# Attention of a fused attention and MLP kernel: five runs on TensorE per pair of heads instead of seven, in another order of scores

**Trace summary.** One profiled execution on the slowest core, in us unless ns is written; L12 is line 12 of the kernel. 1 busy time (PEld: TensorE's weight loads), 2 busy tenths in 40 slices (PEclk: granted clock), 3 DMA queues, 4 the chain that ended last, 5 costly groups with the idle time before them and its releaser, 6 DMA issues.

```text
span 766.7 us, 12726 instructions
## 1 busy us (share of the span) xinstructions
PE 759.0 (99%) x4650; PEld 630.2 (82%) x4650; DVE 333.2 (43%) x656; ACT 242.4 (32%) x616; POOL 208.8 (27%) x170
## 2 busy tenths in 40 slices
PE   8999999999999999999999999999999999999998
PEld 4666666698989889898989999888888888888898
DVE  5677788845545464554573314221230221222030
ACT  6777788833232323232205222200210120020020
POOL 1344455633434343444450197000000000000000
PEclk9999999999999999999999999999999999999999
DMA  7566666330000000000044000000000100100010
GB/s 230 194 194 194 207 197 195 127 110 0 1 0 0 0 0 0 0 0 0 0 164 165 1 0 2 0 1 27 27 0 0 55 0 0 55 0 0 0 56 29
DMA packets 26740, 42.78 MB, mean 56 GB/s; under 512 B 3664, under 2 KB 15952, under 8 KB 26192
## 3 DMA queue, kind: packets, MB, share of 16 engines
q1 hardware_dynamic: 26704, 42.29, 16.8%
HBM read 37.49 MB, written 4.79 MB: 55 GB/s over the span
## 4 chain that ended last, share of the span: by engine, by line
PE 95%; DMA 3%; SPq 0%; DVE 0%; issue 0%; ACT 0%; DVEq 0%; ACTq 0%
PE PS L400 78%; PE PS L460 6%; PE PS L428 6%; PE PS L475 2%; PE PS L490 2%; DMA SPREAD<-inverse 2%; DMA inverse<-PT 1%; PE PS L591 1%; DMA QR<-in_qT 1%; PE PS L594 0%; SPq L323 0%; DVE XU L722 0%; ACT PT L932 0%; DVE NMAX L675 0%; SPq L334 0%
## 5 line engine op out<-in xcount | busy, mean ns | idle before, releaser
L1026 ACT ACTIVATE HH<-PS 128x512 fp32r<-128x512 f32 (+1 forms) x60 | 33.3, 555 | 245.1 <-PE PS L400 245.1
L400 PE MATMUL PS<-UL,C_HI 128*128 128x512 f32 (+1 forms) x240 | 88.3, 368 | 0.0
L400 PE MATMUL PS<-UH,C_HI 128*128 128x512 f32 (+1 forms) x240 | 88.3, 368 | 0.0
L400 PE MATMUL PS<-UH,C_LO 128*128 128x512 f32 (+1 forms) x240 | 88.3, 368 | 0.0
L400 PE MATMUL PS<-HH,C_HI 128*128 128x512 f32 (+1 forms) x240 | 88.3, 368 | 0.0
L400 PE MATMUL PS<-HH,C_LO 128*128 128x512 f32 (+1 forms) x240 | 88.3, 368 | 0.0
L922 ACT ACTIVATE PR<-PS,NMAX 128x64 f32<-128x64 f32 (+2 forms) x144 | 74.9, 526 | 18.5 <-DVE NMAX L675 17.5
L884 DVE SCALAR_TENSOR_TENSOR HL_FRONT<-PS,HH 128x512 fp32r<-128x512 f32 (+1 forms) x50 | 31.9, 638 | 96.6 <-ACT HH L1026 96.6
L400 PE MATMUL PS<-HL_FRONT,C_HI 128*128 128x512 f32 (+1 forms) x200 | 73.6, 368 | 0.0
L675 DVE TENSOR_REDUCE NMAX<-PS 128x1 f32<-128x64 f32 (+2 forms) x144 | 64.3, 484 | 19.2 <-PE PS L428 18.6
L1036 POOL TENSOR_TENSOR XL<-RB,XH 128x384 fp32r<-128x384 f32 x48 | 51.0, 1080 | 73.0 <-ACT XH L943 73.0
(11 more groups left out here) (104 smaller groups left out, 1418.3 us busy)
## 6 DMA issues: line engine op xcount, KB each, us to landing
KR<-in_kT SPq DMA_DIRECT2D x15, 576.0 KB, 4.8
C_RAW<-in_w_c SPq DMA_DIRECT2D x2, 3072.0 KB, 10.7
QR<-in_qT SPq DMA_DIRECT2D x15, 320.0 KB, 4.9
SPREAD<-inverse SPq DMA_DIRECT2D x32, 144.0 KB, 3.0
VB<-in_v SPq DMA_DIRECT2D x16, 256.0 KB, 4.0
out<-XU SPq DMA_DIRECT2D x4, 1024.0 KB, 3.9
WKR_RAW<-in_w_kr SPq DMA_DIRECT2D x8, 384.0 KB, 4.3
WV_RAW<-in_w_v SPq DMA_DIRECT2D x8, 256.0 KB, 4.8
```

The source lines that it names most:

```text
L400: last = nc.tensor.matmul(o, a, b, start=start and i == 0, stop=stop and i == n - 1)
L1026: nc.scalar.activation(HH[:, f, 0:width], PS[:, f % 3, 0:width], ACT.Relu).then_inc(h_hi, 1)
```

**Starting point.**

| what | value |
|---|---|
| time, median of 3 | 769.29 us (767.22 to 770.61) |
| profiled execution | 768.58 us, span 766.7 us |
| PE busy | 759.0 us, 99% |
| DVE busy | 333.2 us, 43% |
| ACT busy | 242.4 us, 32% |
| POOL busy | 208.8 us, 27% |
| chain that ended last | PE 95%, DMA 3% |

**Reference program.**

```python
# q, k, v: (4, 8, 576, 64)
scores = q @ k.T / sqrt(64)                  # per batch and head
scores = where(pos_i // 64 >= pos_j // 64, scores, -1e9)
attn = exp(scores - max(scores)); attn /= sum(attn) + 1e-9
x = (attn @ v) as (4, 576, 512)
xk, xr = mu_k * x + (1 - mu_k) * x_prev, mu_r * x + (1 - mu_r) * x_prev
x = sigmoid(xr @ w_r) * (relu(xk @ w_k) ** 2 @ w_v)
u = x + (relu(x.T @ w_tok1) @ w_tok2).T
out = u + relu(u @ w_ch1) @ w_ch2
```

**Patch.** Step n becomes nine transposes (row blocks 3, 4 and 5 and the inverses), six scores of the next pair (3, 4, 0, 1, 5, 2), sixteen transposes (7, 6, 0 to 2, 8), the scores 6, 7 and 8, and the values. The first three row blocks share one PSUM bank, the others have banks of their own, and which half of the array a row block begins on is a table (SWAPPED). Transposes are copied in six full banks and one block: five copies on ACT, two on DVE where it had three. The front's values come as four multiplications per head for three. DVE takes the sums and the front of the pair before first, then maxima 3 and 4, the back, the other maxima with the two copies among them. The mixes run one pair later on ACT and GpSimd. Values and queries are issued between the two DMAs of the inverses, one pair ahead for the values; the weights come as 16 pieces from pair 1 on, the mixing factors at pair 3.

```diff
-GROUPS = ((0, 1), (2, 3), (5,), (4,), (8,), (8,), (7,), (6,))
-IN_BACK_BANK, WITH_INVERSES = 4, 5
-GROUP_OF = (0, 0, 1, 1, 3, 2, 7, 6, 5)
-BY_ACT, BY_DVE = (0, 1, 2, 5, 7), (3, 4, 6)
+FIRST_SCORES, SCORES = (3, 0, 1, 2, 4, 5, 6, 7, 8), (3, 4, 0, 1, 5, 2, 6, 7, 8)
+FIRST_MAXIMA, MAXIMA = (3, 0, 1, 2, 4, 5, 6, 7, 8), (3, 4, 5, 0, 1, 2, 6, 7, 8)
+FIRST_EXPS, EXPS = (3, 2, 0, 1, 4, 5, 6, 7, 8), (3, 4, 5, 2, 0, 1, 6, 7, 8)
+SCORE_BANK = (6, 6, 6, 0, 1, 2, 0, 1, 2)
+SCORE_AT = (0, BLOCK, 3 * BLOCK, 0, 0, 0, 0, 0, 0)
+SWAPPED = (1, 1, 1, 1, 0, 0, 0, 1, 0, 1)
+
+
+GROUPS = (((3, 0), (3, 1), (5, 1), (5, 2)), ((4, 0), (4, 1), (4, 2), (5, 0)), ((8, 4),),
+          tuple((7, b) for b in range(4)), tuple((6, b) for b in range(4)),
+          ((0, 0), (1, 0), (2, 0), (2, 1)), tuple((8, b) for b in range(4)))
+PIECES = ((),) + tuple((n,) for n in range(12)) + ((12, 13), (14, 15), ())
+TURNED_BANK = (4, 3, 5, 5, 4, 3, 7)
+THREES, FOURS, INVERSE, SEVENS, SIXES, SMALL, EIGHTS = range(7)
+FRONT = (THREES, FOURS, SMALL)
+GROUP_OF = (SMALL, SMALL, SMALL, THREES, FOURS, FOURS, SIXES, SEVENS, EIGHTS)
+BY_ACT, BY_DVE = (THREES, FOURS, INVERSE, SIXES, SEVENS), (SMALL, EIGHTS)
...
             for n in range(PAIRS):
                 inverses_out(*divmod(n, 2))
+                if n + 1 < PAIRS:
+                    values(*divmod(n + 1, 2))
+                if n + 4 < PAIRS:
+                    queries(*divmod(n + 4, 2))
                 inverses_in(*divmod(n, 2))
+                for i in PIECES[n]:
+                    weights(i)
                 if n + 3 < PAIRS:
                     keys(*divmod(n + 3, 2))
-                if n + 4 < PAIRS:
-                    queries(*divmod(n + 4, 2))
-                if n + 2 < PAIRS:
-                    values(*divmod(n + 2, 2))
-                if n % 2 and n < PAIRS - 4 or n == PAIRS - 4:
-                    weights((n + 2) // 2)
+                if n == 3:
+                    sp.dma_start(MU[:, 0, :], mu_k.rearrange("(c p) -> p c", p=P), allow_slow_non_contiguous=True).then_inc(mu_in, 16)
+                    sp.dma_start(MU[:, 1, :], mu_r.rearrange("(c p) -> p c", p=P), allow_slow_non_contiguous=True).then_inc(mu_in, 16)
...
+                if j in (3, 4, 5) and pair:
+                    pe.wait_ge(exp_done, raised(*prior, {3: 6, 4: 7, 5: 8}[j]) + E_FREE)
+                elif j == 0 and pair > 1:
+                    pe.wait_ge(x_front_done, pair * 3 - 3 + XF_FREE)
+                elif j == 6:
+                    pe.wait_ge(exp_done, raised(it, s, 3) + E_FREE)
+                elif j == 8:
+                    pe.wait_ge(exp_done, raised(it, s, 5) + E_FREE)
+                    if pair:
+                        pe.wait_ge(pt_dve, kept_by_dve(*prior, SMALL))
+                elif j == 7:
+                    pe.wait_ge(exp_done, raised(it, s, 4) + E_FREE)
+                w, bank, at0 = width(j), SCORE_BANK[j], SCORE_AT[j]
                 for c, (lo, hi) in enumerate([(0, w)] if w <= 512 else [(0, w // 2), (w // 2, w)]):
-                    swapped = (j + c) % 2
+                    swapped = SWAPPED[j + c]
                     for h in range(2):
                         rows = slice(DH, P) if h != swapped else slice(0, DH)
-                        last = nc.tensor.matmul(PS[DH * h:DH * h + DH, bank + c, 0:hi - lo], QS[rows, s, j + c, :],
+                        last = nc.tensor.matmul(PS[DH * h:DH * h + DH, bank + c, at0:at0 + hi - lo], QS[rows, s, j + c, :],
...
             def turn(it, s, g):
 
                 pair = it * 2 + s
-                pe.wait_ge(exp_done, count(it, s, GROUPS[g][-1]) + 1 + E_FREE)
-                if g == WITH_INVERSES:
+                prior = divmod(pair - 1, 2)
+                if g == THREES:
+                    pe.wait_ge(exp_done, raised(it, s, 5 if pair else 8) + E_FREE)
+                    if pair:
+                        pe.wait_ge(pt_act, kept_by_act(*prior, SIXES))
+                elif g == FOURS:
+                    pe.wait_ge(exp_done, raised(it, s, 8) + E_FREE)
+                elif g == INVERSE:
                     pe.wait_ge(rinv_done, pair + 1)
-                    if pair < PAIRS - 1:
-                        pe.wait_ge(exp_done, count(*ahead(it, s, 1), 2) + 1 + E_FREE)
-                elif g == IN_BACK_BANK:
+                    if pair:
+                        pe.wait_ge(pt_act, kept_by_act(*prior, SEVENS))
+                elif g == SEVENS:
+                    pe.wait_ge(exp_done, raised(it, s, 7) + E_FREE)
+                    pe.wait_ge(pt_act, kept_by_act(it, s, INVERSE))
+                elif g == SIXES:
+                    pe.wait_ge(pt_act, kept_by_act(it, s, THREES))
+                elif g == SMALL:
+                    pe.wait_ge(pt_act, kept_by_act(it, s, FOURS))
+                else:
                     pe.wait_ge(x_back_done, pair + XB_FREE)
-                elif g == 0 and pair:
-                    pe.wait_ge(pt_dve, kept_by_dve(*divmod(pair - 1, 2), 6))
-                elif g == 1 and pair:
-                    pe.wait_ge(pt_act, kept_by_act(*divmod(pair - 1, 2), 7))
-                elif g in (2, 3):
-                    pe.wait_ge(pt_act, kept_by_act(it, s, g - 2))
-                elif g == 6:
-                    pe.wait_ge(pt_act, kept_by_act(it, s, 2))
-                elif g == 7:
-                    pe.wait_ge(pt_dve, kept_by_dve(it, s, 3))
-                if g < 2:
-                    blocks = [(j, b) for b in range(g + 1) for j in GROUPS[g]]
-                elif g == WITH_INVERSES:
-                    blocks = [(8, 4)]
-                else:
-                    blocks = [(GROUPS[g][0], b) for b in range(min(GROUPS[g][0] // 2 + 1, 4))]
-                for n, (j, b) in enumerate(blocks):
+                for n, (j, b) in enumerate(GROUPS[g]):
                     first = POFF[j] + P * b
-                    last = nc.tensor.matmul(PS[:, turned_bank_of(s, g), P * n:P * n + P], PR[:, first:first + P],
+                    last = nc.tensor.matmul(PS[:, TURNED_BANK[g], P * n:P * n + P], PR[:, first:first + P],
                                             IDF[:, :], is_transpose=True, start=True, stop=True)
                 last.then_inc(t_ready, 1)
...
+                for b, first, step, n, at0 in ((0, 0, 1, 2, 0), (0, 2, 3, 4, P), (1, 3, 3, 4, P), (2, 10, 3, 2, 2 * P)):
+                    turned = PT[:, P * first:P * (first + step * n)].rearrange("p (j h q) -> p j h q", h=2 * step, q=BLOCK)
                     for h in range(2):
-                        last = nc.tensor.matmul(PS[DH * h:DH * h + DH, 6, P * b:3 * P], VB[:, s, b, DH * h:DH * h + DH],
-                                                turned[:, :, h, :], start=b == 0, stop=b == 2)
+                        last = nc.tensor.matmul(PS[DH * h:DH * h + DH, 6, at0:at0 + BLOCK * n], VB[:, s, b, DH * h:DH * h + DH],
+                                                turned[:, :, h, :], start=b == 0, stop=n == 2)
...
-                for gs, js in (((0, 1), (0, 1, 2, 3)), ((2, 3, 4), (4, 5)), ((5, 6, 7), (6, 7, 8))):
-                    for g in gs:
-                        turn(it, s, g)
-                    for j in js if more else ():
-                        scores(*ahead(it, s, 1), j)
+                for g in (THREES, FOURS, INVERSE):
+                    turn(it, s, g)
+                for j in SCORES[0:6] if more else ():
+                    scores(*ahead(it, s, 1), j)
+                for g in (SEVENS, SIXES, SMALL, EIGHTS):
+                    turn(it, s, g)
+                for j in SCORES[6:9] if more else ():
+                    scores(*ahead(it, s, 1), j)
                 weigh_front(it, s)
                 weigh_back(it, s)
...
+                src, dst = turned_and_place(g)
                 nc.vector.tensor_copy(dst, src).then_inc(pt_dve, 1)
 
             def step(it, s, before, more, chunk):
                 inverse_sums(it, s)
-                for j in range(NB):
-                    if more:
-                        maximum(*ahead(it, s, 1), j)
-                    if j == 1 and before:
-                        keep_back(*before)
-                    if j == 2 and before:
-                        keep_front(*before)
-                    if j == 3:
-                        keep_turned(it, s, 3)
-                    if j == 5:
-                        keep_turned(it, s, 4)
-                        keep_turned(it, s, 6)
+                if before:
+                    keep_front(*before)
+                for j in (3, 4) if more else ():
+                    maximum(*ahead(it, s, 1), j)
+                if before:
+                    keep_back(*before)
+                for j in (5, 0, 1, 2) if more else ():
+                    maximum(*ahead(it, s, 1), j)
+                for g in BY_DVE:
+                    keep_turned(it, s, g)
+                for j in MAXIMA[6:9] if more else ():
+                    maximum(*ahead(it, s, 1), j)
                 if chunk is not None:
...
-                keep_turned(it, s, 0)
```

(163 more changed lines are left out.)

13 lines of the change are left out of this document (1 added, 12 removed).

**Estimate beforehand.** The prediction took TensorE to set the pace in the attention, at 9.17 us a pair. Some 13 steps gaining about 0.35 us, with nothing from the start and perhaps a little lost at the end, gave 764.8 us, range 761.5 to 769.0.

**After the run.** Run time went down by 0.51%.

| | before | after |
|---|---|---|
| median of 13 runs | 769.04 us (767.18 to 772.21) | 765.79 us (763.83 to 768.01) |
| ratio | 1 | 0.9949, 95% interval 0.9937 to 0.9961 |
| profiled execution | 768.58 us, span 766.7 | 765.27 us, span 763.5 |
| first multiplication of the next stage | 157.89 us | 154.67 us |
| behind it to the end of the span | 608.8 us | 608.8 us |

The kernel became faster by 0.5%, and the profile puts all of it in the attention: 3.2 us up to the next stage, nothing behind it.

The account below looks back on a forecast made before the run.

Parts of the forecast that it names:

- seams and columns on TensorE: Attention, per pair: two seams of 0.17 us fewer (0.34 us) and 1504 for 1568 longer-half columns (0.1 us), together up to 0.45 us.
- Not all of that will stay: Attention step: longer DVE chain, ACT near 7.9 us and an early reciprocal's transpose keep the period at 8.8 us, not 8.72.
- too long a loop: Attention: score-to-transpose loop outlasts PE's work, period 9.15 us or more, late weight split, 770 us; slower had chance 0.12.
- The term of 13 steps at 0.35 us: Attention: some 13 steps gain about 0.35 us each, 4.5 us.
- The start brings nothing: Attention's start: first transposes wait for all exponentials of pair 0, giving back the second pair's 0.95 us wait for spread inverses.
- The end may lose a little: Attention's end: may lose a little, as GpSimd's last weight pieces arrive later; no size given.

**Why the prediction came out right, and where its steps were off.**

The forecast was 764.8 us and a gain of 4.5 us; measured were 765.79 us and a ratio of 0.9949 (0.9937 to 0.9961), 3.3 us by the medians and 3.9 by the ratio.

**The main cause was named rightly: seams and columns on TensorE.** The kernel is bound by TensorE in the attention, and the change takes 0.43 us off each pair there. A seam, the gap on TensorE between a run of transposes and one of scores, was read as 0.17 us from the profile before; with the two removed seams put back and the columns left alone, the step went from 8.74 to 9.07 us, and the kernel to 769.58 us, the time of before (ratio 0.9999; 1.48 us of late weights at the end are in its profile). The narrow and wide scores side by side were estimated at 0.1 us; with 256 columns more on the longer half of the array the scores took 0.42 us more, so the change's 64 are worth 0.105. In 14 steps that is about 6 us.

The Trainium skill's page "TensorEngine Tiling (Array Packing)", section "Key Properties", says that a change of the tiling mode drains TensorE, and that tiles work independently of one another. The trace agrees with both: the 0.16 to 0.17 us stand where 128x128 transposes and 64x64 scores meet, while the back's values load right behind the front's, which have the same mode (the front's 16 loads from 92.00 took 1.28 us, the back's began at 93.24); and 384 columns hid behind 960.

**"Not all of that will stay" had the wrong reason.** The forecast put the step at 8.8 us because DVE and ACT would become too long a loop, with ACT at 7.9 us. ACT had 7.1 to 7.5 us of work in 8.74, DVE up to 7.4, and steps without a wait for transfers ran at what TensorE needs, 8.74 us, so the loop stayed hidden. The term of 13 steps at 0.35 us should have been 14 at 0.42 to 0.43.

**"The start brings nothing" was off by 1.5 us.** The first transposes wait for all exponentials of pair 0, as was said; the values of pair 0 began 1.5 us later than before (19.62 and 19.69 us for 18.14) in profiles where the clock stayed up, and 3.2 us later in the change's own profile, where the granted clock fell to 0.61 and 0.56 behind 1.93 us of idle time. Some 0.8 us of the 1.5 arose ahead of that wait, and the forecast passed over them: the first four scores of pair 0 now stand on one half of the array and took 2.40 us for 1.56. With one of the four on the other half they took 0.92 us, and the first transposes began at 12.97 us for 13.84; but as the same columns took 1.56 us before, how much the halves cost there stays open. What was to pay for this, the second pair's wait of 0.95 us for the spread inverses, didn't go away: it came back a step later as 1.02 and 1.56 us in two profiles with the change's issue order (none at that place in the change's own). Filling the idle time with small multiplications brought nothing (766.02 us, a ratio of 0.9951): 10 of the change's 13 executions had a mean granted clock of 1.00 without that, and in the profile with the filled start 1.56 us went into the inverses' wait.

The Trainium skill's page "TensorE: Matmul & The Clock Gate", in Part 1, says that the moment at which the clock rises under sustained matmuls varies from run to run. It says so of the rise; here the fall varies as well. Behind idle time of 1.93 or 1.94 us ahead of the first transposes the granted clock was low in one profile and 1.00 in five.

**"The end may lose a little" was right, by about 1 us, but not for the reason given.** From the values of pair 14 to the next stage it took 10.20 us for 9.23. In the profile after the change the transposes of the last pair wait 0.88 us for copies out of shared PSUM banks, which no scores of a next pair fill, and the values 0.44 us; GpSimd's last weight piece was split at 153.99 us, 0.68 us before the next stage began, and held up nothing. In other profiles the late weights were the limit. With banks of their own for these transposes the 0.88 us went away, and in its one profile the next stage started no sooner: it waited 1.18 us for GpSimd's split. It waited 1.48 us for it with the two seams put back, and 1.29 us with the values and queries issued later.

**A term that the sum didn't have: the order of the transfers.** The forecast passed over the values and queries issued between the two transfers of the inverses. Without that, with all the rest of the change in place, the kernel took 771.59 us, 0.45% longer than before (ratio 1.0045, 1.0029 to 1.0061). The change transposes the inverses early in a step. Issued right behind the step's large transfers, 4.5 KB held up the second transfer for 4.4 to 5.4 us in eight steps, for about 2.0 us in the change; score 0 waited 4.8 us in all for the inverses, and the end became longer too. In the same profile the 4.5 KB took 1.3 to 2.1 us where the keys had gone out 3.7 us or more ahead of them. The place of the values and queries is worth about 1% of the kernel against the new order without it; whether another order of transfers would do as well wasn't tried. With the weight pieces ahead of the inverses as well, the kernel took 768.25 us (ratio 0.9993).

The Trainium skill's page "DMA: Bandwidth & Descriptors", section "Queues, rings and completion order", says that each DMA engine takes the descriptors of a ring in their order. The trace agrees: the 4.5 KB took 4.4 to 5.4 us with large transfers issued just ahead of them.

Errors of the two signs nearly cancelled: about 1.5 us more from the steps than forecast, against 1.5 us at the start, 1 us at the end and the waits for the inverses. So it is partly luck that the forecast came within 1 us. How much of the last is lost in an ordinary run stays open. In three profiles with the change's steps and order of transfers, the 14 steps took 0.7, 3.6 and 4.5 us more than 14 undisturbed ones (2.3 in the profile before), and each is one execution.

**What to carry to other kernels.**

On an engine that is busy throughout, look for time in the gaps between runs of different kinds: count the changes of matmul shape in a period, price one from the timeline, and reorder to have fewer. When a small transfer stands in a loop, read what has been issued ahead of it on its queue; an earlier producer can make it later if it falls right behind the large ones. Read the first and the last round of a pipeline by themselves, since a new order that is dense in the middle has nothing to fill its waits with there, and what balances two halves over a whole run of scores can be lopsided for the first few.

**What was not expected of the hardware.**

- A transfer of 4.5 KB was done 1.3 to 2.1 us behind its issue where the keys had been issued 3.7 us or more ahead of it, and 4.4 to 5.4 us behind its issue in eight steps of the same profile, right after values, queries, weights and keys of some 1.5 MB.
- After 1.93 us of idle time TensorE's granted clock was 0.61 and 0.56 for the next 4.07 us in one execution, and 1.00 in five others with 1.93 or 1.94 us of idle time.
- Matmuls of 64x64 on the two halves of the array ran side by side so well that 384 columns on one half of the array cost nothing beside 960 on the other: 1.64 ns for each column of the longer half alone.
